# Zeros scattered to dropped rows in place of a clear of the output, four weight chunks in place of six during attention, placing ahead of gates, and a turn moved

### What does this kernel compute?

```python
# attention: state = gamma * state + k v^T ; y = scale * q state
x = attn_out.transpose(0, 2, 1, 3).reshape(B * S, H * D)
# layer 1: rows with x @ w_skip > 0 go to expert argmax(x @ w_gate)
y[mask] = gate_w[mask, None] * (np.maximum(xc[mask] @ w1[e], 0) @ w2[e])
out[do_compute] = xc + y              # the other rows pass unchanged
# layer 2: every row, but an expert takes at most capacity = 384 rows, in order
if counts[e] < capacity: disp[e, counts[e]] = x[i]; keep[i] = True; ...
out = np.zeros((N, D), dtype=np.float32)
if keep[i]: out[i] = gate_w[i] * y[expert_idx[i], pos[i]]   # dropped rows are zero
```

### What was edited?

Four parts. The output is no longer cleared during attention; in the loop, VectorE makes a list of the dropped rows (`late_dropped`) and GpSimd scatters a zero row to each through 12 indirect DMAs, with kept rows out of bounds. Four chunks, not six, are requested during attention; the other four and `w_wide`, now ahead of them, follow the first gather. The gates of the first nine row groups are computed after both placings, in one piece with the last three, and `last_rows` moves behind `find_gates`, reading `slot_id0`. The turn into the third of the four jobs after layer 1 (into job 10) stands between `output(2)` and `output(3)` like the other turns, not behind both.

```diff
@@ -23,7 +23,7 @@
 HP = H // 2
 HC = CH // 2
 FIRST_WEIGHTS = 9
-WEIGHTS_DURING = 6
+WEIGHTS_DURING = 4
 STEPS = B * 2 * HP
 NL = 1 + 2 * E
 SPLIT = 2
@@ -96,7 +96,7 @@
 LATE_AT = 96
 NP = 3
 LATE = 2
-BODY_STEPS = 85
+BODY_STEPS = 86
 
 
 def program(nc, q_cols, k_cols, k_rows, v_rows, w_route, moe_w1, moe_w2, moe2_w1, moe2_w2, capacity, consts, out):
@@ -145,6 +145,8 @@
         tmp2 = sb("tmp2", [P, G])
         total = sb("total", [P, G])
         keep = sb("keep", [P, G])
+        token = sb("token", [P, G])
+        dropped = sb("dropped", [P, G], I32)
         gate = sb("gate", [P, G])
         gate2 = sb("gate2", [P, G])
         passes = sb("passes", [P, 1])
@@ -281,7 +283,8 @@
         extra_stored = sem("extra_stored")
         small_in = sem("small_in")
         lg2_in = sem("lg2_in")
-        out_cleared = sem("out_cleared")
+        dropped_found = sem("dropped_found")
+        dropped_stored = sem("dropped_stored")
         state_link = sem("state_link")
 
         consts_set = sem("consts_set")
@@ -472,9 +475,6 @@
                     sp.wait_ge(o_done, n + 1)
                     load_cols(1, n)
                     load_rows(1, n)
-                if n == 2 * HP:
-                    sp.wait_ge(zeros_set, 1)
-                    sp.dma_start(out.rearrange("(g p) d -> p g d", p=P), repeat(zero[:, 0:DM], 1, G)).then_inc(out_cleared, 16)
 
             win = Windows(sp)
             with sp.Fori(0, win.reg) as r:
@@ -496,11 +496,11 @@
                         sp.wait_ge(o_done, FIRST_WEIGHTS + m)
                     elif m == WEIGHTS_DURING:
                         hold(sp, gathered[0], r * 96 + 16)
+                        sp.wait_ge(w_stored, 16)
+                        sp.wait_ge(chunk_used[1], r * RUN + 2)
+                        sp.dma_start(w_wide[:].rearrange("p e d -> p (e d)"), w_next.rearrange("e d -> (e d)").partition_broadcast(P)
+                                     ).then_inc(w_wide_in, 16)
                     load_part(jobs[m // 4], m % 4)
-                sp.wait_ge(w_stored, 16)
-                sp.wait_ge(chunk_used[1], r * RUN + 2)
-                sp.dma_start(w_wide[:].rearrange("p e d -> p (e d)"), w_next.rearrange("e d -> (e d)").partition_broadcast(P)
-                             ).then_inc(w_wide_in, 16)
                 for job in jobs[2:E + SPLIT]:
                     for c in range(4):
                         load_part(job, c)
@@ -527,6 +527,8 @@
             nc.gpsimd.tensor_copy(ones_b[:], const("ones"))
             nc.gpsimd.tensor_copy(iota_b[:], const("iota"))
             nc.gpsimd.tensor_copy(vals[:, :, 0:NID], const("ids").rearrange("p (g v) -> p g v", v=NID))
+            ids = const("ids").rearrange("p (g v) -> p g v", v=NID)
+            nc.gpsimd.tensor_tensor(token[:], ids[:, :, 0], ids[:, :, 1], ALU.add)
             nc.gpsimd.memset(offset[:], 0.0)
             nc.gpsimd.memset(passes[:], 0.0)
             nc.gpsimd.tensor_copy(cap_f[:], cap_i[:, 0:1]).then_inc(consts_set, 1)
@@ -568,6 +570,13 @@
                     in_=idle_yo[:, e], in_offset=None,
                     bounds_check=N - 1, oob_is_err=False).then_inc(idle_stored, 16)
 
+            def scatter_dropped(g):
+
+                nc.gpsimd.indirect_dma_start(
+                    out=out, out_offset=bass.IndirectOffsetOnAxis(ap=dropped[:, g:g + 1], axis=0),
+                    in_=zero[:, 0:DM], in_offset=None,
+                    bounds_check=N - 1, oob_is_err=False).then_inc(dropped_stored, 16)
+
             def scatter_late(job, t):
 
                 nc.gpsimd.indirect_dma_start(
@@ -576,7 +585,6 @@
                     bounds_check=N - 1, oob_is_err=False).then_inc(yo_free[job.par], 16)
 
             pool.wait_ge(zero_row, 16)
-            pool.wait_ge(out_cleared, 16)
             win = Windows(pool)
             with pool.Fori(0, win.reg) as r:
                 jobs = jobs_of(r)
@@ -603,6 +611,9 @@
                 for job in late[0:3]:
                     hold(pool, turned, late[0].n)
                     gather_late(job)
+                hold(pool, dropped_found, r + 1)
+                for g in range(G):
+                    scatter_dropped(g)
                 win.read(r)
                 hold(pool, idle_out_ready, r + 1)
                 hold(pool, y_taken, late[0].n + 1)
@@ -627,6 +638,7 @@
                     hold(pool, yo_free[a], r * 176 + 176)
                     hold(pool, next_free[a], r * 64 + 64)
                 hold(pool, idle_stored, r * 32 + 32)
+                hold(pool, dropped_stored, r * 192 + 192)
                 pool.sem_inc(all_stored, 1)
 
 
@@ -964,7 +976,6 @@
             dve.wait_ge(hot_ready[0], 1)
             route.put(carry(carried, 0, EARLY, hot_b, E))
             ranks(0, EARLY, route, 1)
-            gates(gate, 0, EARLY, route, exp_done[0], 1)
             dve.wait_ge(rank_ready[0], 1)
             place(slots0, P, rank, range(0, EARLY), slots_ready[0])
             sum_logits(2 * B - 1)
@@ -975,7 +986,7 @@
             ranks(EARLY, G, route, 2)
             dve.wait_ge(rank_ready[0], 2)
             place(slots0, P, rank, range(EARLY, G), slots_ready[0])
-            gates(gate, EARLY, G, route, exp_done[0], 2)
+            gates(gate, 0, G, route, exp_done[0], 2)
 
             def split(job, c):
 
@@ -1017,9 +1028,8 @@
 
             def last_rows(chain):
 
-                found = ps_e[:, 0:NID * E].rearrange("p (v e) -> p v e", v=NID)
-                chain.step(nc.vector.tensor_copy(last_at[:], found[:, 0, E - LATE:]))
-                chain.step(nc.vector.tensor_tensor(last_at[:], last_at[:], found[:, 1, E - LATE:], ALU.add))
+                chain.step(nc.vector.tensor_copy(last_at[:], slot_id0[:, 0, E - LATE:]))
+                chain.step(nc.vector.tensor_scalar(last_at[:], last_at[:], -float(N), None, ALU.add))
 
             def last_slots(i, chain):
 
@@ -1130,6 +1140,13 @@
             def late_place():
 
                 place(slots1, 2 * P, rank2, range(G), slots_ready[1])
+
+            def late_dropped(chain):
+
+                chain.put(nc.vector.tensor_scalar(leaves[:], token[:], float(N), None, ALU.add))
+                chain.done()
+                nc.vector.scalar_tensor_tensor(out=dropped[:], in0=keep[:], scalar=float(N), in1=leaves[:],
+                                               op0=ALU.mult, op1=ALU.add).then_inc(dropped_found, 1)
 
             def late_gates(chain):
 
@@ -1168,11 +1185,11 @@
                 chain = Chain(dve, body_link, r, BODY_STEPS)
                 dve.wait_ge(slots_mapped[0], r + 1)
                 find_ids(1, slot_id0, ids_ready[0], chain)
-                last_rows(chain)
                 gate_parts(gate, chain)
                 carry_gates(carried_g, hot_b[:], gates_carried[0])
                 dve.wait_ge(gates_mapped[0], r + 1)
                 find_gates(1, slot_gate0, gates_placed[0], chain)
+                last_rows(chain)
                 split(jobs[0], 2)
                 split(jobs[0], 3)
                 idle_choose(chain)
@@ -1219,6 +1236,7 @@
                 relu(jobs[E + 1], 0)
                 split(jobs[E + 1], 3)
                 relu(jobs[E + 1], 1)
+                late_dropped(chain)
                 late_gates(chain)
                 late_windows(chain)
                 for job in jobs[E + SPLIT:]:
@@ -1542,11 +1560,8 @@
                     elif this.at == 3:
                         idle_map()
                     output(this, 2, late_count if this.at == E else None)
-                    if this.at != E + 1:
-                        turn(nxt)
+                    turn(nxt)
                     output(this, 3)
-                    if this.at == E + 1:
-                        turn(nxt)
                     hidden(nxt, 0, {E - 1: turn_y, E: late_map}.get(this.at))
                     if this.at == E - 1:
                         add_last(0)
```

### Where does the old version spend its time?

How to read it: one execution, slowest core, us unless ns; L and a number is a source line. 1 busy time by engine, 2 the same in 40 slices (tenths; PEclk the granted TensorE clock), 3 DMA queues, 4 the chain that set the end, 5 groups by cost and what they waited for, 6 DMA issues and landing times.

```text
span 391.9 us, 7520 instructions
## 1 busy us (share of the span) xinstructions
PE 375.9 (96%) x2864; PEld 340.3 (87%) x2864; DVE 267.2 (68%) x518; ACT 171.1 (44%) x217; POOL 79.5 (20%) x69
## 2 busy tenths in 40 slices
PE   4999999879999999999999999999999999999994
PEld 3888888668998899889989889989989899898983
DVE  2877777772999899999876648665583645647340
ACT  2344543524245324433533536644454555436410
POOL 1010000060331433242515051303122030020202
PEclk9999999999999999999999999999999999999999
DMA  7999999759999999999902189976676476330100
GB/s 268 357 376 380 375 330 404 247 205 390 388 390 389 391 388 379 344 327 364 348 2 74 39 287 387 344 243 225 196 252 228 156 284 200 136 144 1 54 0 35
DMA packets 57267, 101.18 MB, mean 258 GB/s; under 512 B 7684, under 2 KB 19844, under 8 KB 57104
## 3 DMA queue, kind: packets, MB, share of 16 engines
q1 hardware_dynamic: 48032, 86.05, 61.6%
q0 software_dynamic: 4128, 11.04, 8.1%
q10 hardware_dynamic: 5072, 3.61, 2.8%
HBM read 89.58 MB, written 12.68 MB: 261 GB/s over the span
## 4 chain that ended last, share of the span: by engine, by line
PE 92%; DMA 4%; ACT 2%; issue 1%; POOL 0%; SPq 0%; DVE 0%; ACTq 0%; POOLq 0%; DVEq 0%
PE ps_h L1408 39%; PE ps_y L1443 30%; PE ps_s L1275 4%; PE ps_u L1287 3%; PE ps_r L1321 3%; PE ps_o L1308 3%; PE ps_y L1455 3%; PE ps_t L1377 3%; PE ps_o L1300 2%; DMA x_rows<-rows 2%; DMA table<-in_consts 1%; DMA xg<-x_rows,slot_id 1%; ACT w_hi L723 0%; PE ps_e L1368 0%; ACT x_f L728 0%
## 5 line engine op out<-in xcount | busy, mean ns | idle before, releaser
L983 DVE TENSOR_TENSOR w_lo<-raw,w_hi 128x2048 fp32r<-128x2048 f32 x48 | 109.3, 2287 | 24.9 <-ACT w_hi L723 24.5
L723 ACT CAST w_hi<-raw 128x2048 fp32r<-128x2048 f32 x48 | 90.6, 1901 | 7.0 <-PE ps_y L1443 5.7
L1408 PE MATMUL ps_h<-x_f,raw 128*128 128x128 f32 x768 | 89.0, 276 | 1.4 <-ACT x_f L728 1.4
L1408 PEld LDWEIGHTS ps_h<-x_f,raw 128*128 128x128 f32 x768 | 87.8, 192 | 2.8 <-issue 1.0
L1443 PE MATMUL ps_y<-w_hi,h_hi 128*128 128x512 f32 x176 | 71.3, 405 | 0.0
L994 DVE SCALAR_TENSOR_TENSOR h_lo<-ps_h,h_hi 128x512 fp32r<-128x512 f32 x48 | 33.1, 690 | 55.8 <-ACT h_hi L732 55.7
L732 ACT ACTIVATE h_hi<-ps_h 128x512 fp32r<-128x512 f32 x48 | 28.7, 598 | 94.3 <-PE ps_h L1408 94.3
L1443 PE MATMUL ps_y<-w_hi,h_lo 128*128 128x512 f32 x176 | 69.0, 392 | 0.0
L1443 PE MATMUL ps_y<-w_lo,h_hi 128*128 128x512 f32 x176 | 68.6, 390 | 0.0
L536 POOL DMA_INDIRECT xg<-x_rows,slot_id x22 | 31.0, 1410 | 147.3 <-PE ps_t L1377 54.4
L1443 PEld LDWEIGHTS ps_y<-w_hi,h_lo 128*128 128x128 f32 x176 | 33.0, 188 | 7.3
(11 more groups left out here) (177 smaller groups left out, 401.9 us busy)
## 6 DMA issues: line engine op xcount, KB each, us to landing
raw<-in_moe_w SPq DMA_DIRECT2D x64, 1024.0 KB, 7.8
q_t<-in_q_cols SPq DMA_DIRECT2D x16, 192.0 KB, 6.0
k_t<-in_k_cols SPq DMA_DIRECT2D x16, 192.0 KB, 6.0
x_rows<-rows ACTq DMA_DIRECT2D x8, 384.0 KB, 7.5
out<-zero SPq DMA_DIRECT2D x1, 3072.0 KB, 13.1
k_in<-in_k_rows SPq DMA_DIRECT2D x15, 192.0 KB, 6.5
v_in<-in_v_rows SPq DMA_DIRECT2D x15, 192.0 KB, 6.4
w_wide<-w_next SPq DMA_DIRECT2D x1, 2048.0 KB, 15.6
```

What stands on the lines that cost most here:

```text
L723: nc.scalar.copy(w_hi[c], raw[:, 4 * job.par + c, :]).then_inc(hi_done[c], 1)
L983: nc.vector.tensor_tensor(w_lo[c], raw[:, 4 * job.par + c, :], w_hi[c].bitcast(F32), ALU.subtract).then_inc(lo_done[c], 1)
L1408: last = pe.matmul(dst, wt[:, kk * QF + fb * P:kk * QF + (fb + 1) * P], xt[:, kk, :], start=(kk == 0 and z == 0), stop=(kk == KD - 1 and z ...
```

### How fast was the old version?

| what | value |
|---|---|
| time, median of 3 | 394.23 us (393.64 to 394.23) |
| the profiled execution's own time, its span | 393.67 us, 391.9 us |
| PE busy | 375.9 us, 96% |
| DVE busy | 267.2 us, 68% |
| ACT busy | 171.1 us, 44% |
| POOL busy | 79.5 us, 20% |
| granted TensorE clock | 1.0 of full speed throughout |
| DMA over the span | 101.18 MB, mean 258 GB/s |
| clear of the output, 3,072 KB | 1 DMA, 13.1 us from issue to landing |
| store of attention rows, 384 KB each | 8 DMAs, median 7.5 us |
| `w_wide`, 2,048 KB | 1 DMA, 15.6 us |

### What did the forecast say?

The prediction took TensorE to work without a gap from the first gather, so only gaps before and inside the expert jobs move the end: 394.2 + 2.0 (lateness) - 0.7 (moved turn) = 395.5 us, between 391.8 and 398.3 us 8 times in 10.

### What happened to the run time?

New time over old: 1.0117, so slower.

The kernel takes 398.19 us (median, 397.40 to 399.17) where it took 393.52 us beside it: 1.0117 times as long, 95% interval 1.0094 to 1.0141. It is slower by 4.7 us.

A forecast was written before the change was run, and what follows sets the result against it.

The forecast's parts named there:

- The first gather: Before the expert jobs: starts about 1.6 us sooner, as the row numbers, ready at 76.35, end the wait; gain 1.6 us.
- the part of the two chunks: Last row store before the gather: without the 3 MB clear and two chunks, queue empty, store lands in about 3.5 us.
- Chunk 6: Weight loads after the gather: fourth in the queue from about 82.4 us, it lands near 97.5.
- The sum: Loads up to chunk 6: `w_wide`, chunks 4 and 5, 0.6 MB of gathers and itself, 5.9 MB at 388 GB/s, 15 us.
- VectorE was to begin its split 3 us late: Job 1: VectorE begins splitting chunk 6 near 99.5 instead of 96.45, with nothing to spare afterwards in its fixed order.
- TensorE was to run about 2 us late in the end: Jobs 1 and 2: TensorE, with 1.1 to 2 us in hand against VectorE, runs about 2 us late instead of 1.6 early.
- The moved turn: Before job 10: moving the turn takes away a 0.68 us wait, counted as 0.7 us won.
- The twelve scatters: GpSimd: near 1.3 us each, they fill idle time behind gathers already issued; nothing on the path.
- The forecast's way to the other side: Near 430 GB/s, or kinder order, VectorE starts in time; gains of 1.6 and 0.7 us stay: 391.9 us; faster outcome 0.37.

### Why was the prediction right about the side and wrong about the size?

The main cause: with four of the first eight 1 MB weight chunks requested during attention instead of six, 2 MB of weights come after the first gather of rows instead of before it, in a stretch in which the DMA engines are full. The third chunk of job 1 (the second of the 18 expert jobs) lands at 99.2 us, VectorE begins its split at 101.2 instead of 96.5, and TensorE waits 4.7 us for it and then works at half clock for a while. With six chunks again, and nothing else put back, the kernel took 391.9 us instead of 398.2, and the wait was gone; with five it took 394.7 us.

The prediction said 395.5 us, 1.3 us slower than before; it was slower by 4.7 us. Point by point:

- The first gather was to start about 1.6 us sooner, as the last store of attention rows would no longer wait behind a full DMA queue. It started 2.1 us sooner, and the first expert matmul came at 81.54 instead of 83.39. Of the 2.1 us, 0.6 were there before the store: it was issued at 70.76 instead of 71.40. The kernels tried afterwards, all without the clear of the output, issued it between 69.8 and 71.2 us, and only one trace has the clear, so whether the 0.6 us come from it is not shown. The other 1.5 us are the change's: the gather starts 5.4 us behind the store's issue instead of 6.9. The store landed in 2.7 us, and the row numbers ended the wait, as forecast. What was wrong in the reason is the part of the two chunks: with six chunks requested and the output not cleared, the store landed in 2.7 to 2.8 us as well, and the gather again started 5.4 us behind its issue. Asking for fewer chunks bought nothing.
- Chunk 6, job 1's third, behind the 2 MB `w_wide` and two chunks, was to land near 97.5. This is the first step that failed, in its size: it landed at 99.2. The sum used 388 GB/s from 82.4 us and counted 5.9 MB. The engines moved 370 GB/s from 82 to 99 us, which makes 6.3 MB, so both the rate and the amount were off by 5 to 7%. From the request of `w_wide` at 80.27 to chunk 6's landing the queue of the weights moved 6.11 MB, of which `w_wide` and the three chunks up to this one are 5.24: about 0.9 MB belonged to chunks requested behind it, and the sum had none of those. The queue of the gathers moved 0.57 MB, as counted. The Trainium skill, "DMA: Bandwidth & Descriptors", section "Where 436 GB/s comes from", gives about 358 GB/s as one core's half of the 716 GB/s of an HBM stack. This kernel runs on one core, and before the change it ran 60 us at 385 GB/s, above that share, so here the measurement decides.
- VectorE was to begin its split 3 us late, with nothing to spare afterwards. It began 4.7 us late, and the fixed order passed this on whole: the ReLU that TensorE needed ended at 106.9 instead of 102.2. The mechanism is right.
- TensorE was to run about 2 us late in the end. (With the 2.0 us that it had in hand at job 1 and 1.1 at job 2, VectorE's 3 us make 1 us at job 1, where the forecast put the 2, and 2 us only at job 2.) It began job 1's output matmuls 2.9 us late, after waiting 4.7 us. Here the second step failed: a term was missing, the clock, which the forecast put at nothing. It fell to 1.2 GHz, and twelve matmuls took 4.58 us instead of 2.84, which is 1.7 us more. At the output of job 2 TensorE stood 4.6 us behind the kernel before (122.01 against 117.41), and 4.5 to the end of the layer. VectorE's ReLU had ended there at 120.99, so TensorE no longer waited for it: VectorE's lateness alone would have let it begin at about 121.1, 3.7 us late, and the clock added about 0.9. With the wait filled by ten dummy matmuls the twelve took 2.97 us, and 0.8 us of the 1.7 was kept, the rest being bounded by VectorE. So of the 2.6 us beyond the forecast 2, some 1.7 are the late chunk and 0.9 the clock. The granted clock was 0.57 from 107 to 111 us and 1.0 before the wait. The Trainium skill, "TensorE: Matmul & The Clock Gate", section "HAM oscillation — how this bites in real kernels", describes a loop in which waits for DMA let the clock drop, so that the next matmuls start cold, and this trace agrees.
- The moved turn was to take away a wait of 0.68 us. It did: behind it the lag is 3.8 us instead of 4.5 (in the chain of waits the hidden matmuls of the third job after layer 1 begin at 223.62 against 219.80). The twelve scatters were to lie on no path. They lie on none: GpSimd is 20.6 us busier, and the kernel with only the two load changes put back took 391.1 us.

The terms of the profiled execution add up: 1.85 us won at the gather, 4.7 lost waiting, 1.75 lost to the clock, 0.65 won at the turn and 0.3 in the job behind it give 3.65; the last group of output matmuls began 3.6 us later (379.39 against 375.78), and the span grew by 3.7. The median of all runs grew by 1 us more: three of the six took 398.8 to 399.2 us, and only the profiled one, at 397.4, has a trace. The mean granted clock of the other five was 0.989 to 0.990 against its 0.994, but two of those five were as fast as it was, so where the last microsecond went stays open.

The forecast's way to the other side (near 430 GB/s, or an order kinder to chunk 6) did not come: the rate was 370. Putting `w_wide` behind the four chunks did bring job 1's chunk in time, yet took 396.1 us, since job 2's third chunk was then late (110.6 us) and TensorE waited 3.0 us there. So it is the amount, not the order alone. What the missing clear alone and the placing alone are worth within the 2.7 us that the rest of the change won was not tried.

### What carries over to other kernels?

Before a prefetch is cut to let a transfer through, look at what that transfer waits behind once the other changes are in, and at what the DMA engines will do in the gap: here they stood at 61 GB/s for 14 us, and then had to move 6.3 MB at once. Whatever is requested behind a chunk can still take bandwidth before it lands (here about 0.9 MB). Where an engine with a fixed order is 97% busy through a layer (VectorE from 100 to 160 us in the kernel before), TensorE pays for its late start, and to the microseconds of the wait those of the lowered clock are to be added. Count the bytes up to the first deadline, and again up to the second: moving one transfer behind the others only moves the wait.

### What did the runs show of the hardware?

- The time lost to the clock did not follow the length of the wait. Behind 1.6 us and behind 4.7 us of waiting alike, eight or nine 512-column matmuls ran at 0.43 us start to start instead of 0.23, and the group of twelve took 4.57 and 4.58 us. Behind 3.0 us, in the kernel with `w_wide` last, it was longer: all twelve ran at 0.43 us, 5.46 us in all. Behind 0.7 us of waiting, in the kernel with ten dummy matmuls, the granted clock stayed at 1.00.
- An fp32 matmul of 256 columns stands as two matmuls in the trace, and takes 0.44 us: 20 of them took 8.88 us, 10 took 4.56.
- An indirect scatter whose rows are nearly all out of bounds still costs GpSimd about 1.3 us from one to the next (220.26, 221.58, 222.88), and twice 2.8 to 3.1 us. That nearly all are out of bounds shows in the bytes of GpSimd's queue: 11.05 MB where it moved 11.04 without the twelve.
- Two more 1 MB loads requested during attention did not delay the 384 KB store issued after them once the 3 MB clear was gone: it landed in 2.7 to 2.8 us with four, five and six chunks, and in 5.95 us with six chunks and the clear.
